# Attention scores of steps 2 to 13 in three rounded passes, thresholds on ScalarE, and moved loads in a fused attention, MoE and MLP kernel

**Trace summary.** The page is one execution under the profiler, slowest core; times in us unless marked ns, Lnnn a source line. Parts: engine busy times, 40 slices in busy tenths (PEclk is TensorE's granted clock), DMA queues, the critical chain, the costliest instruction groups (busy, mean ns, idle before and its releaser), DMA issues.

```text
span 1056.2 us, 20898 instructions
## 1 busy us (share of the span) xinstructions
PE 1021.2 (97%) x6712; PEld 849.9 (80%) x6712; DVE 626.5 (59%) x1484; ACT 505.3 (48%) x1020; POOL 585.6 (55%) x672
## 2 busy tenths in 40 slices
PE   7999999999966999999999999999999999999996
PEld 5777777777745888888888889999999999999995
DVE  6998889898855222222222228767666666666663
ACT  5777777777744222222222224554555555455542
POOL 3344444444346868886540617866556565565564
PEclk9999999999986999999999999999999999999998
DMA  8165425441074899998552736300100100000000
GB/s 205 36 170 160 116 76 166 123 121 43 24 222 141 260 281 340 356 341 285 200 169 92 238 122 199 89 31 23 39 1 31 31 17 13 30 30 0 11 20 31
DMA packets 97526, 128.87 MB, mean 122 GB/s; under 512 B 34400, under 2 KB 51808, under 8 KB 96928
## 3 DMA queue, kind: packets, MB, share of 16 engines
q1 hardware_dynamic: 72544, 66.54, 21.5%
q0 software_dynamic: 18880, 53.22, 15.9%
q10 hardware_dynamic: 6016, 7.96, 2.2%
HBM read 111.70 MB, written 16.00 MB: 121 GB/s over the span
## 4 chain that ended last, share of the span: by engine, by line
PE 70%; DVE 1%; ACT 1%; DMA 0%; issue 0%; POOLq 0%; POOL 0%; ACTq 0%; DVEq 0%
PE ps L1136 22%; PE ps L1137 21%; PE ps L1138 21%; PE ps L1162 2%; PE ps L1132 1%; PE ps L1074 1%; PE ps L1211 1%; PE ps L1084 1%; ACT junk L849 0%; DMA xs_near<-x_tok,inv_i 0%; PE ps L1023 0%; PE ps L1031 0%; DVE lg L1426 0%; POOLq L1614 0%; POOL out L713 0%
## 5 line engine op out<-in xcount | busy, mean ns | idle before, releaser
L616 POOL TENSOR_TENSOR wl<-stage,wh 128x512 fp32r<-128x512 f32 x128 | 161.8, 1292 | 28.3 <-DMA stage<-w 13.3
L733 POOL TENSOR_TENSOR mg<-mw,mr 128x384 f32<-128x384 f32 x96 | 117.4, 1223 | 74.0 <-DVE mr L1571 73.5
L791 ACT ACTIVATE ex<-sc,rmin 128x576 f32<-128x576 f32 x144 | 111.6, 776 | 77.8 <-DVE sc L1342 77.8
L739 POOL TENSOR_TENSOR gl<-mg,gh 128x384 fp32r<-128x384 f32 x96 | 98.2, 1023 | 79.0 <-ACT gh L928 78.1
L1136 PE MATMUL ps<-yth,winh 128*128 128x384 f32 x384 | 131.1, 341 | 0.0
L1138 PE MATMUL ps<-yth,winl 128*128 128x384 f32 x384 | 129.6, 338 | 0.0
L1137 PE MATMUL ps<-ytl,winh 128*128 128x384 f32 x384 | 129.0, 336 | 0.0
L1352 DVE SCALAR_TENSOR_TENSOR pm<-sc,thr,ex 128x576 f32<-128x576 f32 x144 | 116.7, 812 | 19.1 <-POOL thr L579 15.3
L1342 DVE TENSOR_SCALAR_CACHE_REDUCE sc<-ps,nscale 128x576 f32<-128x576 f32 x144 | 116.9, 813 | 9.4 <-PE ps L983 8.6
L579 POOL TENSOR_SCALAR thr<-rmin,taup 128x1 f32<-128x1 f32 x144 | 75.1, 522 | 76.2 <-DVE sc L1342 74.1
L1137 PE MATMUL ps<-woutl,gh 128*128 128x512 f32 x288 | 113.6, 394 | 0.0
(11 more groups left out here) (193 smaller groups left out, 2252.2 us busy)
## 6 DMA issues: line engine op xcount, KB each, us to landing
stage<-w SPq DMA_DIRECT2D x128, 256.0 KB, 5.6
wh<-w POOLq DMA_DIRECT2D x32, 1024.0 KB, 8.3
y_dense<-yo ACTq DMA_DIRECT2D x25, 256.5 KB, 5.2
q_t<-qT SPq DMA_DIRECT2D x16, 288.0 KB, 3.4
k_t<-kT SPq DMA_DIRECT2D x16, 288.0 KB, 3.7
vb<-v SPq DMA_DIRECT2D x16, 288.0 KB, 4.4
stage<-w_in SPq DMA_DIRECT2D x16, 256.0 KB, 3.2
winh<-w_in POOLq DMA_DIRECT2D x1, 4096.0 KB, 13.8
```

Source lines behind the costliest of these rows:

```text
L616: g.tensor_tensor(dst, raw, src.bitcast(F32), ALU.subtract).then_inc(w_split, 1)
L733: g.tensor_tensor(mg[:, f % 2, :], mw[:, f % 2, :], mr[:, f % 2, :], ALU.mult).then_inc(g_done, 1)
L739: g.tensor_tensor(gl[:, f % 4, :], mg[:, f % 2, :], gh[:, f % 4, :].bitcast(F32), ALU.subtract).then_inc(gl_ready, 1)
L791: act.activation(ex[:, i % 2, t * S:(t + 1) * S], sc[:, i % 2, t * S:(t + 1) * S], ACT.Exp, bias=rmin[:, i % 2, t:t + 1], scale=-1.0).then ...
```

**Starting point.**

| | before |
|---|---|
| time, median of 3 runs | 1063.75 us (1060.96 to 1064.24) |
| profiled execution | 1057.86 us, span 1056.2 us |
| TensorE matmul busy | 1021.2 us (97%), 6712 instructions |
| VectorE busy | 626.5 us (59%) |
| ScalarE busy | 505.3 us (48%) |
| GpSimd busy | 585.6 us (55%) |
| shares of the chain that ended last | PE 70%, DVE 1%, ACT 1%, DMA 0% |
| 100 to 200 us (attention): PE, DVE, ACT, POOL busy | 99.27, 88.98, 73.17, 45.79 us |

**Task.**

```python
def _attn_ref(q, k, v, tau) -> np.ndarray:
    scale = 1.0 / np.sqrt(q.shape[-1])
    scores = scale * np.matmul(q, k.transpose(0, 1, 3, 2))
    thresh = np.max(scores, axis=-1, keepdims=True) - tau
    scores = np.where(scores >= thresh, scores, -1000000000.0)
    scores = scores - np.max(scores, axis=-1, keepdims=True)
    attn = np.exp(scores)
    attn = attn / (np.sum(attn, axis=-1, keepdims=True) + 1e-09)
    return np.matmul(attn, v).astype(np.float32)
# _moe_ref: rows routed to the expert of the largest logit,
#   out[mask] = gate_w[mask, None] * (np.maximum(x[mask] @ w1[e], 0.0) @ w2[e])
# _moe2_ref: h = x @ w_in; g = h * np.tanh(softplus(h)); return g @ w_out
```

**Patch.** The scores of steps 2 to 13 are made by three matmuls of float32r operands in place of one of float32, for each lane and half. Their high parts (`qh`, `kh`) come by rounding DMAs that GpSimd issues, their low parts (`ql`, `kl`) by subtractions on GpSimd. Steps 0, 1, 14 and 15 and all tail units keep the float32 matmul. The thresholds move from GpSimd to ScalarE, just ahead of the exponential of the same tile. The first step's query load is split: 192 of 576 columns go first, and the rest after the key load. TensorE runs eight matmuls on a tile of ones before the first scores. The low parts of expert 0's weights and the load of expert 1's first quarter come at later units; the other quarters of expert 1 are loaded once the last unit is masked, where they waited for it to be normalised.

```diff
--- before.py
+++ after.py
@@ -78,6 +78,7 @@
 NG = NT // GT_
 LAG = 4
 HEAD = 4
+START_IDLE = 8
 YW = D + 1
 TY = 7
 
@@ -154,11 +155,16 @@
     AFTER = end[0]
 
     q_t = [None] * 2
+    kh = [nc.alloc_sbuf_tensor_at(f"kh{a}", [P, S], F32R, offset=WB + HALF + a * S * 4) for a in range(2)]
+    kl1 = nc.alloc_sbuf_tensor_at("kl1", [P, S], F32R, offset=WB + HALF + 2 * S * 4)
     mid = [WB + HALF + HALF // 4]
     sc = sb("sc", [P, 2, W2], F32, mid)
     ex = sb("ex", [P, 2, W2], F32, mid)
     q_t[0] = sb("q_t0", [P, HEADS, S], F32, mid)
     assert mid[0] <= WB + 2 * HALF
+    qh = [nc.alloc_sbuf_tensor_at(f"qh{a}", [P, S], F32R, offset=mid[0] + a * S * 4) for a in range(2)]
+    ql = [nc.alloc_sbuf_tensor_at(f"ql{a}", [P, S], F32R, offset=mid[0] + (2 + a) * S * 4) for a in range(2)]
+    assert mid[0] + 4 * S * 4 <= WB + 2 * HALF + HALF // 4
     mid = [WB + 2 * HALF + HALF // 4]
     pm = sb("pm", [P, 2, W2], F32, mid)
     pt = sb("pt", [P, 2, W2], F32, mid)
@@ -221,6 +227,7 @@
     lane_f = sb("lane_f", [P, P], F32, sta)
     kept = sta[0]
     k_t = sb("k_t", [P, BUFS, S], F32, sta)
+    kl = [sb("kl0", [P, S], F32R, sta), kl1]
     sta = [kept]
     z = sb("z", [P, NT, E], F32, sta)
     incl = sb("incl", [P, E, NT], F32, sta)
@@ -282,6 +289,9 @@
     tau_in = sem("tau_in")
     const_gp = sem("const_gp")
     cvec = sem("cvec")
+    q_rest = sem("q_rest")
+    qk_cast = [sem(f"qk_cast{i}") for i in range(HEADS)]
+    qk_low = sem("qk_low")
     qk_in = [sem(f"qk_in{i}") for i in range(BUFS)]
     v_in = [sem(f"v_in{i}") for i in range(BUFS)]
 
@@ -431,13 +441,22 @@
         return BODY * (H // HEADS + k + 1)
 
     def low_after(c):
-        return BODY + 3 * c
+        return BODY * (1 + c // 3) + (2, 4, 8)[c % 3] if c < CH_E else NUNIT - 8 + 2 * (c - CH_E)
 
     def high_after(j):
-        return 3 + 10 * j
+        return 3 + 10 * j if j < QUARTERS else NUNIT - 10
+
+    def split(t):
+        return HEADS <= t < STEPS - HEADS
+
+    def cast_after(t):
+        return BODY * (t // HEADS - 1) + (3, 7)[t % HEADS]
+
+    def split_after(t, j):
+        return (BODY * (t // HEADS - 1) + 5 if t % HEADS == 0 else BODY * (t // HEADS)) + j
 
     EARLY = CH_E + CQ
-    assert low_after(EARLY) < NUNIT
+    assert low_after(EARLY - 1) < NUNIT
 
     def route_tiles(gr):
 
@@ -460,8 +479,11 @@
     def _(sp):
         def load(t):
             buf = t % BUFS
-            sp.dma_start(q_t[buf // HEADS][:, buf % HEADS, :], q_rows[t]).then_inc(qk_in[buf], 16)
+            w = P + DH if t == 0 else S
+            sp.dma_start(q_t[buf // HEADS][:, buf % HEADS, 0:w], q_rows[t, :, 0:w]).then_inc(qk_in[buf], 16)
             sp.dma_start(k_t[:, buf, :], k_rows[t]).then_inc(qk_in[buf], 16)
+            if t == 0:
+                sp.dma_start(q_t[0][:, 0, w:S], q_rows[t, :, w:S]).then_inc(q_rest, 16)
             sp.dma_start(vb[:, buf, 0:TPP, :], v_rows[t].rearrange("(c p) d -> p c d", p=P)).then_inc(v_in[buf], 16)
             even = t % HEADS == 0
             own, odd = (v[t, 1, 0:PAIRS * P], v[t, 1, PAIRS * P:S]) if even else (v[t, 0, DH:S], v[t, 0, 0:DH])
@@ -571,24 +593,38 @@
         g.memset(thr_n[:, :, 0:1], -1.0).then_inc(const_gp, 1)
         g.wait_ge(cvec, 2)
 
-        def threshold(body, i):
-
-            for t in range(LANES):
-                g.wait_ge(max_done, tiles_before(body, i) + t + 1)
-                g.sem_inc(pool_passed, 1)
-                g.tensor_scalar(thr[:, i % 2, t:t + 1], rmin[:, i % 2, t:t + 1], taup[:, :], None,
-                                ALU.add).then_inc(thr_ready, 1)
-
         def row_sums(body, i):
 
             g.wait_ge(masked, tiles_before(body, i) + LANES)
             g.sem_inc(pool_passed, 1)
             g.tensor_scalar(osum[:, i % 2, :], rsum[:, i % 2, :], 1e-9, None, ALU.add).then_inc(summed, 1)
 
+        def cast_qk(t):
+
+            a = t % HEADS
+            g.dma_start(qh[a][:, :], q_rows[t]).then_inc(qk_cast[a], 16)
+            g.dma_start(kh[a][:, :], k_rows[t]).then_inc(qk_cast[a], 16)
+
+        def low_qk(t, j):
+
+            a, buf = t % HEADS, t % BUFS
+            if j == 0:
+                g.wait_ge(qk_cast[a], 32 * (t // HEADS))
+                g.wait_ge(qk_in[buf], 32 * (t // BUFS + 1))
+            low, raw, high = (ql[a], q_t[buf // HEADS][:, buf % HEADS, :], qh[a]) if j == 0 else (kl[a], k_t[:, buf, :], kh[a])
+            g.tensor_tensor(low[:, :], raw, high[:, :].bitcast(F32), ALU.subtract).then_inc(qk_low, 1)
+
         def attention(b):
             for i in range(ITER):
-                threshold(b, i)
+                for t in range(STEPS):
+                    if split(t) and unit(b, i) == cast_after(t):
+                        g.wait_ge(max_done, tiles_before(b, i) + LANES)
+                        cast_qk(t)
                 row_sums(b, i)
+                for t in range(STEPS):
+                    for j in range(2):
+                        if split(t) and unit(b, i) == split_after(t, j):
+                            low_qk(t, j)
                 for j in range(QUARTERS):
                     if unit(b, i) == high_after(j):
                         load_quarter(0, 0, j)
@@ -644,11 +680,13 @@
 
         for b in range(NITER):
             attention(b)
-        g.wait_ge(normed, NUNIT)
+        g.wait_ge(masked, LANES * NUNIT)
         for i in range(1, QUARTERS):
             load_quarter(1, 1, i)
-        for i in range(1, 3):
-            low_quarter(1, 1, 1, i)
+        g.wait_ge(transposed, 2 * NUNIT)
+        low_quarter(1, 1, 1, 1)
+        g.wait_ge(pv_done, NUNIT)
+        low_quarter(1, 1, 1, 2)
 
         def gather(s):
             got = x_first[s] if s < FIRST else x_near if s < NEAR else x_far if s < FAR else x_next if s < AHEAD else x_last
@@ -788,6 +826,8 @@
                 act.wait_ge(max_done, n + 1)
                 if t == 0:
                     wait(act, masked, tiles_before(body, i - 1))
+                act.activation(thr[:, i % 2, t:t + 1], rmin[:, i % 2, t:t + 1], ACT.Identity,
+                               bias=taup[:, :]).then_inc(thr_ready, 1)
                 act.activation(ex[:, i % 2, t * S:(t + 1) * S], sc[:, i % 2, t * S:(t + 1) * S], ACT.Exp,
                                bias=rmin[:, i % 2, t:t + 1], scale=-1.0).then_inc(exp_done, 1)
 
@@ -817,6 +857,7 @@
                 if not (last and i + 3 >= ITER):
                     exp(b, i + 3)
 
+        act.wait_ge(cvec, 1)
         exp(0, 0)
         act.wait_ge(norms_e, 2)
         act.activation(er0[:, :], ne[:, :], ACT.Ln).then_inc(ln_e, 1)
@@ -954,6 +995,9 @@
 
     @block.tensor
     def _(pe):
+        pe.wait_ge(const_gp, 3)
+        for k in range(START_IDLE):
+            pe.matmul(ps[:, OT0:OT0 + P], ones[:, :], ones[:, :], start=True, stop=True)
         pe.wait_ge(const_gp, 4)
 
         def scores(body, i):
@@ -961,6 +1005,8 @@
             st, r = buf_of(i), i % BODY
             if r % PAIRS == 0 and not tail(i):
                 pe.wait_ge(qk_in[st], (body + i // ITER) * 32 + 32)
+            if body == 0 and i == 1:
+                pe.wait_ge(q_rest, 16)
             wait(pe, max_done, tiles_before(body, i))
             if tail(i):
                 pe.sem_inc(pe_passed, 1)
@@ -975,6 +1021,21 @@
                                           k_t[rows, st + t, h * S // 2:(h + 1) * S // 2], start=True, stop=True)
                         if h == 1:
                             m.then_inc(scores_done, 1)
+                return
+            t = (body * ITER + i) // BODY * HEADS + r // PAIRS
+            if split(t):
+                if r % PAIRS == 0:
+                    pe.wait_ge(qk_low, 2 * (t - 1))
+                a = t % HEADS
+                for h in range(2):
+                    for n, (lhs, rhs) in enumerate(((qh[a], kh[a]), (ql[a], kh[a]), (qh[a], kl[a]))):
+                        for lane in range(LANES):
+                            rows = slice(lane * DH, lane * DH + DH)
+                            q0 = r % PAIRS * P + lane * DH
+                            m = pe.matmul(s_psum(lane)[:, h, :], lhs[rows, q0:q0 + P],
+                                          rhs[rows, h * S // 2:(h + 1) * S // 2], start=n == 0, stop=n == 2)
+                            if h == 1 and n == 2:
+                                m.then_inc(scores_done, 1)
                 return
             for h in range(2):
                 for lane in range(LANES):
```

**After the run.** Run time went down by 0.76%.

The kernel after takes 1053.73 us (median of 5 runs, 1053.08 to 1055.74) against 1062.76 us before (median of 5), a ratio of 0.9924 with a 95% interval of 0.991 to 0.9938: 0.76% faster, about 8 us of a forecast 15.5. The profiled execution of before, 1057.86 us, was quicker than every timed run of it (lowest 1060.96 us), so the two traces lie closer together than the times.

A forecast was written before the change was run, and what follows sets the result against it. TensorE's time per attention unit was taken to set the pace, with VectorE close behind. Passes 13 us, thresholds 1, start 1.5 and loads nothing summed to 15.5 us saved: 1048 us, range 1037 to 1061.

The forecast's parts named there:

- 13 from the three passes: Attention, steps 2 to 13: of 17 us saved on TensorE over 48 units, 13 us counted as reaching the end.
- 1 from the thresholds: Attention masks: 15.3 us of threshold waits go, but thresholds now precede ScalarE's exponential, so 1 us of gain is counted.
- 1.5 from the start: First scores: idle matmuls bring the faster rate forward and the smaller query load lands keys sooner, together 1.5 us.
- nothing from the loads: Routing: expert 1's loads lie beside a chain of TensorE, VectorE and ScalarE and bring nothing.
- the two lanes' rounded matmuls run side by side: Attention scores: the lanes overlap, so twelve matmuls a unit, six per lane, take 0.81 us.
- 0.135 us from the MLP: Attention scores: a rounded matmul of 288 columns takes about 0.135 us, scaled from 0.18 us for 384 in the MLP.
- The losing case: Attention scores: lanes don't overlap, 1.62 us in place of 1.17, 0.45 us slower per unit, about 1083 us; slower: chance 0.14.
- 0.36 us a unit on TensorE: Attention scores, steps 2 to 13: TensorE's 1.17 us a unit falls to 0.81, 17 us over 48 units.
- VectorE is near its own limit: Attention: VectorE's masks will wait for exponentials instead, so 13 of 17 us are counted.
- stay off the path: GpSimd: its new subtractions and DMA issues replace its thresholds and cost no time.

**Why the prediction was right in its direction and too large in its size.**

The forecast was 1048 us, 15.5 us faster: 13 from the three passes, 1 from the thresholds, 1.5 from the start, nothing from the loads. The measured gain is 0.76%, about 8 us. By single parts, each done or undone alone, it is made of 7.4 us from the passes, 2.1 us from the start, 2.1 us from the loads and a loss of 1.6 us by the thresholds: 10.0 in all, against 8.1 measured for the whole, and each part is uncertain by 1 to 2 us. That the time fell well inside the range of 1037 to 1061 us is in part luck: the start and the loads brought about as much more than was counted as the thresholds brought less.

- **The main cause of the gain is the three rounded passes.** With only the scores of the kernel after made by float32 matmuls again, it took 1059.04 us, 0.9994 of before where after has 0.9924, and attention ended 5.74 us later. That the two lanes' rounded matmuls run side by side held: the trace shows pairs that start 0.13 us apart, where the prediction had scaled 0.135 us from the MLP. The losing case, lanes one after the other and 1083 us, did not come.
- **The step that failed was the size of that term: 0.36 us a unit on TensorE, of which 13 us would reach the end.** TensorE's step over the scores shrank by 0.18 us, from 1.17 to 0.99, half of the forecast. The prediction put twelve matmuls at one even pace; in the trace the first pair takes 0.24 us and the last 0.22, until the transpose behind it, and only the four between take 0.13 to 0.14. Over 48 units 0.18 us makes 8.6 us, and attention ended only 5.74 us earlier.
- **What kept the rest is ScalarE, and not VectorE's own work.** The prediction held back a quarter of the term since "VectorE is near its own limit". A second reciprocal on VectorE in each unit of after cost nothing (1053.1 us, 0.9933 of before). But 136 of after's 144 masks start less than 0.06 us behind the end of ScalarE's exponential, ahead of which the threshold now stands. With the threshold operations taken out and no tile moved, the kernel took 1048.83 us, 0.9873 of before. Most of its units then take 3.62 us, just 0.18 less than the 3.80 of before; in after half of these take 3.72 or 3.73. Which link of the chain from score copy through threshold, exponential and mask to TensorE holds each of the other units was not separated.
- **Taking more off TensorE brings less and less.** With the products of the low parts left out, which took another 0.5 us a unit off TensorE, the kernel came down by only 7.4 us, and TensorE's waits for ScalarE's copy of the output grew to 33.5 us in the weight loads and 16.7 us in the matmuls, against 18.0 and 5.2. The Trainium skill, page "TensorEngine Tiling (Array Packing)", section "Performance Considerations", warns that tiling speeds up TensorE but not the reading of PSUM, and that the copies may then bound. The trace agrees in this: TensorE, relieved here by fewer passes and not by more tiling, waits longer for a copy out of PSUM.
- **The thresholds cost time where 1 us of gain was counted.** Moved alone they made the kernel 0.15% slower (1063.14 us). VectorE's 15.3 us of waits for them were real, but TensorE set the pace behind them: VectorE's waits for scores rose from 8.6 to 15.0 us in their place. On ScalarE each threshold delays the exponential behind it by 0.2 us.
- **Yet without that move the passes lose as they are built here, and the prediction did not see it.** It said that GpSimd's subtractions and load issues "stay off the path". With the passes alone and the thresholds on GpSimd the kernel took 1076.27 us, 1.4% slower than before, and with GpSimd's casts and subtractions alone, unused, 1075.47 us. The same unused work with the thresholds on ScalarE cost nothing of the kind: that is the kernel of 1059.04 us above, which also has the start and the early loads, worth 4 us of the 16. In the trace the loss lies in the twelve units in which two casts, 0.53 us each to issue, stand ahead of the thresholds in GpSimd's queue. They take 5.08 us in place of 3.80 and 3.70. The subtractions, behind the thresholds, did next to no harm. Whether the thresholds could have stayed on GpSimd with the casts issued behind them was not tried. The forecast added the parts; two of them lose 1.6 us and 15 us alone, and gain about 4 us together (8.1 less 2.1 for the start and 2.1 for the loads).
- **The start brought 2.1 us** where 1.5 was counted (1059.14 us with the start alone). In after's trace the first scores began 0.86 us earlier and took 1.24 us in place of 2.29.
- **The loads brought 1 to 2 us** where nothing was counted. Put back alone they cost 0.20% (1055.55 us), with intervals that overlap, and 1.34 us in the trace between the end of attention and the first expert matmul. They are on no chain themselves, as the prediction said, but GpSimd's subtractions on their data overlapped VectorE's routing operations and made two of them 1.35 us longer together. The move ends GpSimd's work 5.6 us before those operations start.

The time from the first expert matmul to the end is 727.4 us in the trace of before and 730.1 us in that of after. After's trace has two waits of TensorE, 1.09 and 1.70 us, near 331 us that name nothing. Before's profiled execution is the quick one, and the other kernels of the study whose tiles were not moved by 32 bytes have 729.2 to 730.6 us there, whether they carry the change or not, so this is not put down to the change.

**What to carry to other kernels.**

Before work is added to an engine that looks half idle, look at what else stands in its queue and in which order: an operation of 0.3 us that another engine waits for must not stand behind two load issues of 0.5 us each, while subtractions of 1.4 us placed behind it did no harm. A wait in the list is worth taking away only if nothing else ends at the same moment; test it by moving it alone, and test the engine that is thought to be the limit by giving it more to do. When an experiment adds a tile, keep the addresses of all others, or run the bare shift as a control.

**What the runs showed of the hardware that was not expected.**

- **Tile addresses.** An unused 128x1 tile that moved the tiles behind it by 32 bytes (the area of the weights is rounded to 64 bytes and moves by 0 or 64) made the kernel 7 us slower, nearly all of it in the experts and the MLP: a rounded matmul of 384 columns went from 334 to 337 ns at the median. A tile that moved them by 64 bytes, in the run with the extra reciprocal, cost nothing (0.9933 against 0.9924). Which operand is sensitive was not tried, nor how the loss divides between the experts and the MLP by the times.
- **VectorE beside GpSimd.** Operations of 0.31 us on 128x144 took up to 1.43 us while GpSimd subtracted 128x512 tiles.
- **The first and the last pair.** In a unit of rounded matmuls on half the rows the first pair holds the next back for 0.24 us and the last holds back the transpose behind it for 0.22 us, where the others take 0.13. It was not tried whether the switch between full and half rows or the wait for the operands makes it.
- **TensorE's rate at the start.** In the four traces without idle matmuls the first two score groups took 2.29 us each and the third 1.24 us (1.56 in one). In the ten traces with 3.5 to 3.8 us of idle matmuls the first took 1.24 to 2.29 us, the second 1.24 us in nine and 2.29 us in after's, and the third 1.24 us in seven and 1.90 to 2.12 in three. So the idle matmuls brought the faster rate forward in each of them, but not for good, and which group is slow changes between traces with the same start. The granted clock does not tell it: it stands at 1.00 from 0 to 10 us in before, whose first scores took 2.29 us, and at 0.91 in after, whose first took 1.24.
